# Keys turned in 32x32 blocks by VectorE and moved by DMA, in place of identity products on TensorE

## The edit

TensorE no longer transposes the keys of jobs 4 to 23, and ScalarE no longer copies them. For jobs 4 to 19 VectorE transposes the scaled keys in blocks of 32 x 32 into the buffer that held the raw keys, and SyncE issues 16 transfers of 32 partitions x 512 bytes from there back into the buffer of the scaled keys, so that each block lies at its tokens. The increment's products read that buffer. The raw keys of job `j + 2` are loaded at iteration `begin[j] + 3` where they were loaded at `begin[j] - 1`, since their buffer is in use until the transfers are done. Rows 96 to 127 of the key buffers are set to zero at the start by VectorE.

```diff
--- before.py
+++ after.py
@@ -145,7 +145,7 @@
             return 5 if j in (1, 3) else 2
 
         def k_bank(j):
-            return j % 2 if j < B else 4
+            return j % 2
 
         def y_bank(j):
             return (4, 7, 2, 5)[j] if j < B else 4
@@ -189,10 +189,10 @@
         def ps_h2(t):
             return ps[:, t % 5, :]
 
-        names = """set_up zeroed st_zeroed const_ready causal_ready
+        names = """set_up zeroed st_zeroed kt_zeroed const_ready causal_ready
             ft_exped ft_capped ft_logged sums_done m_ready
             exped inv_f scanned logged p_ready ends_kept kt_ready gp_ready qp_ready qt_ready pc_ready
-            kT_done kT_out a_done a_out y_done kv_done s_added s_ready
+            kT_done kT_out kT_turned a_done a_out y_done kv_done s_added s_ready
             mx_kept mx_out mx_in mx_reduced flag_ready
             fsel_zeroed f_set_up f_loaded f_ready fv_loaded fkv_ready fst_ready fw_ready fy_done fy_out
             fy_stored fx_in fx_hi fx_split fh_done fr_ready fwt_ready fg_hi fg_ready fg_used fo_out f2_stored
@@ -205,6 +205,7 @@
         f_in = [sem(f"f_in{i}") for i in range(2)]
         k_in = [sem(f"k_in{i}") for i in range(2)]
         q_in = [sem(f"q_in{i}") for i in range(3)]
+        kT_in = [sem(f"kT_in{i}") for i in range(2)]
         v_in = [sem(f"v_in{i}") for i in range(B)]
         ft_in = [sem(f"ft_in{i}") for i in range(B)]
         w_loaded = [sem(f"w_loaded{i}") for i in range(AHEAD)]
@@ -248,6 +249,14 @@
 
         def key_rows(j):
             return ktT[:, j % 2, :, :]
+
+        def turned(j):
+
+            return kb[:, j % 2, :, :].rearrange("p n t -> p (n t)").rearrange("p (b n c) -> p b n c", b=4, c=Q)
+
+        def key_blocks(j):
+
+            return kt[:, j % 2, :, :].rearrange("p n t -> p (n t)").rearrange("p (q n c) -> p q n c", q=4, c=Q)
 
         def v_rows(j):
             return gb[:, j - 2, :].rearrange("p (h c) -> p h c", c=DV) if j in (2, 3) else vb[:, j % 2, :, :]
@@ -297,8 +306,19 @@
             def load_k(j):
                 if j < NJ:
                     wait(sp, s_["kt_ready"], j - 1)
+                    if B <= j - 2 < NJ - B:
+                        sp.wait_ge(kT_in[j % 2], 256 * ((j - B) // 2))
                     sp.dma_start(kb[0:R, j % 2, :, :].rearrange("p n t -> p (n t)"),
                                  fkq[j][:, 1, :]).then_inc(k_in[j % 2], 16)
+
+            def move_keys(j):
+
+                if j < NJ - B:
+                    sp.wait_ge(s_["kT_turned"], j - B + 1)
+                    for quarter in range(4):
+                        for block in range(4):
+                            sp.dma_start(key_blocks(j)[Q * block:Q * block + Q, quarter, :, :],
+                                         turned(j)[Q * quarter:Q * quarter + Q, block, :, :]).then_inc(kT_in[j % 2], 16)
 
             def load_q(j):
                 if j < NJ:
@@ -355,9 +375,11 @@
                                  ob[:, d, at:at + n]).then_inc(s_["o2_stored"], 16)
 
             def iteration(k):
+                if (j := job(k, 1, 0)) is not None:
+                    move_keys(j)
                 if (j := job(k, -2, 2)) is not None:
                     load_f(j)
-                if (j := job(k, -1, 2)) is not None:
+                if (j := job(k, 3, 2)) is not None:
                     load_k(j)
                 if (j := job(k, 1, 2)) is not None:
                     load_q(j)
@@ -471,7 +493,8 @@
             def decayed_keys(j):
                 pool.wait_ge(k_in[j % 2], 16 * (j // 2 + 1))
                 pool.wait_ge(s_["scanned"], j - B + 1)
-                pool.wait_ge(s_["kT_done"], j - 1)
+                pool.wait_ge(s_["kT_done"], min(j - 1, B))
+                pool.wait_ge(s_["kv_done"], min(j - 1, NJ - B))
                 pool.wait_ge(s_["a_done"], j - 1)
                 k = halves(kt[0:R, j % 2, :, :])
                 m, raw = halves(mb[0:R, j % 2, :, :]), halves(kb[0:R, j % 2, :, :])
@@ -534,9 +557,7 @@
 
             def keys_out(j):
                 act.wait_ge(s_["kT_done"], j + 1)
-                if j >= B:
-                    act.wait_ge(s_["kv_done"], min(j - 1, NJ - B))
-                elif j >= 2:
+                if j >= 2:
                     act.wait_ge(s_["kv_done"], j - 1)
                 nc.scalar.activation(key_rows(j), ps_k(j), ACT.Copy).then_inc(s_["kT_out"], 1)
 
@@ -613,8 +634,6 @@
             def iteration(k):
                 if k % NF == 2 and NF < k < NT and k != SPLIT + 2:
                     x2_out(k // NF - 1)
-                if (j := job(k, 0, 0)) is not None:
-                    keys_out(j)
                 if (j := job(k, 1, -1)) is not None:
                     x1_hi(j)
                 if 0 <= k < NT:
@@ -730,6 +749,7 @@
             nc.vector.memset(parts[0:HC, :, 2, :], 0.0).then_inc(s_["st_zeroed"], 1)
             nc.vector.memset(parts[HC:P, :, 0, :], 0.0).then_inc(s_["st_zeroed"], 1)
             nc.vector.memset(st[:], 0.0).then_inc(s_["st_zeroed"], 1)
+            nc.vector.memset(kt[3 * Q:P, :, :, :], 0.0).then_inc(s_["kt_zeroed"], 1)
 
             def first_cap(j):
                 dve.wait_ge(s_["ft_exped"], j + 1)
@@ -738,6 +758,7 @@
             def first_keys(j):
                 dve.wait_ge(k_in[j % 2], 16 * (j // 2 + 1))
                 dve.wait_ge(s_["m_ready"], j + 1)
+                dve.wait_ge(s_["kt_zeroed"], 1)
                 wait(dve, s_["kT_done"], j - 1)
                 wait(dve, s_["a_done"], j - 1)
                 nc.vector.scalar_tensor_tensor(out=kt[0:R, j % 2, :, :], in0=mb[0:R, j % 2, :, :], scalar=BOUND,
@@ -774,6 +795,14 @@
                     nc.vector.tensor_tensor(new[lo:hi, :, half, :], raw[lo:hi, :, half, :], ones, ALU.mult)
                 later = causal[:, 1:3, :].unsqueeze(1).to_broadcast([P, NP, 2, HC])
                 nc.vector.tensor_tensor(new[:, :, 1::2, :], raw[:, :, 1::2, :], later, ALU.mult).then_inc(s_["a_out"], 1)
+
+            def keys_turned(j):
+
+                if j < NJ - B:
+                    dve.wait_ge(s_["kt_ready"], j + 1)
+                    dve.wait_ge(s_["a_done"], j + 1)
+                    blocks = kt[:, j % 2, :, :].rearrange("p n (b t) -> p n b t", t=Q)
+                    nc.vector.transpose(turned(j).rearrange("p b n c -> p n b c"), blocks).then_inc(s_["kT_turned"], 1)
 
             def queries(j):
                 dve.wait_ge(s_["p_ready"], j + 1)
@@ -873,6 +902,7 @@
                     state(j)
                     x1_lo(j)
                 if (j := job(k, 1, 0)) is not None:
+                    keys_turned(j)
                     mask(j)
                 if 0 <= k < NT:
                     g1_lo(k)
@@ -977,18 +1007,10 @@
         def _(pe):
             def keys(j):
                 pe.wait_ge(s_["kt_ready"], j + 1)
-                if j < B:
-                    pe.wait_ge(s_["p_ready"], j + 1)
-                    wait(pe, s_["kT_out"], j - 1)
-                else:
-                    pe.wait_ge(s_["xs_split"], j - 1 if j > B + 1 else 1)
-                if j == B:
-                    pe.wait_ge(s_["r1_ready"], 2)
-                if j == B + 1:
-                    pe.wait_ge(s_["kT_out"], B + 1)
-
+                pe.wait_ge(s_["p_ready"], j + 1)
+                wait(pe, s_["kT_out"], j - 1)
                 for n in (0, 2, 1, 3):
-                    if j < B and n % 2 == 1:
+                    if n % 2 == 1:
                         for at in (0, HC):
                             ins = nc.tensor.matmul(ps_k(j)[at:at + HC, n, :], kt[0:R, j % 2, n, HC - at:C - at], ident[0:R, 0:R],
                                                    start=True, stop=True, skip_group_check=True, tile_position=(0, at))
@@ -1035,9 +1057,7 @@
                 if j < 2:
                     pe.wait_ge(s_["p_ready"], j + 3)
                 elif j >= B:
-                    pe.wait_ge(s_["kT_out"], min(j + 2, NJ))
-                if j == NJ - 1:
-                    pe.wait_ge(s_["xs_split"], j)
+                    pe.wait_ge(s_["xs_split"], j if j > B else 1)
                 if s > 0:
                     pe.wait_ge(s_["s_ready"], j - B + 1)
                     for d, i, n, at in FROM_STATE:
@@ -1056,12 +1076,14 @@
                     pe.wait_ge(s_["kT_out"], j + 1)
                     pe.wait_ge(s_["a_out"], 3 if j < 2 else 4)
                 else:
+                    pe.wait_ge(kT_in[j % 2], 256 * ((j - B) // 2 + 1))
                     pe.wait_ge(s_["r1_ready"], begin[j + 1] + 1)
                 for n in range(NP):
                     for i in range(4):
                         lo, hi = Q * i, min(Q * i + Q, R)
+                        keys_t = key_rows(j)[:, n, lo:hi] if j < B else key_blocks(j)[:, i, n, 0:hi - lo]
                         v0, v1 = VALUES[i // 2]
-                        ins = nc.tensor.matmul(ps_kv(j)[lo:hi, n, :], key_rows(j)[:, n, lo:hi], v_rows(j)[:, 2 * n + i // 2, v0:v1],
```

(4 more changed lines are left out.)

## The computation

```python
# recurrence, with f = sigmoid(f_logit)
for t in range(768):
    state = f[:, :, t, :, None] * state + einsum('bhd,bhe->bhde', k[:, :, t], v[:, :, t])
    y[:, :, t] = einsum('bhd,bhde->bhe', q[:, :, t], state)
x = y.transpose(0, 2, 1, 3).reshape(3072, 384)
x = square(maximum(x @ moe_w_in, 0)) @ moe_w_out          # first layer
h = x @ moe2_w_in
out = (h * tanh(log1p(exp(h)))) @ moe2_w_out              # second layer
```

## Where the time went without the edit

| | before |
|---|---|
| median of 3 runs | 885.56 us (885.29 to 888.18) |
| span of the profiled execution | 882.5 us |
| TensorE busy | 873.4 us, 99% |
| VectorE busy | 596.8 us, 68% |
| ScalarE busy | 594.8 us, 67% |
| GpSimd busy | 61.4 us, 7% |
| keys, queries and gates of a job, 224 KB a load | 68 loads, 3.4 us from issue to landing |
| weights into `stage`, 384 KB a load | 24 loads, 3.1 us from issue to landing |
| DMA | 25,088 packets, 50.60 MB |

### Profiler output for the unedited kernel

One profiled execution on the slowest core, in us unless ns is written; L12 is line 12 of the kernel. 1 busy time (PEld: TensorE's weight loads), 2 busy tenths in 40 slices (PEclk: granted clock), 3 DMA queues, 4 the chain that ended last, 5 costly groups with the idle time before them and its releaser, 6 DMA issues.

```text
span 882.5 us, 16260 instructions
## 1 busy us (share of the span) xinstructions
PE 873.4 (99%) x6282; PEld 724.2 (82%) x6282; DVE 596.8 (68%) x1054; ACT 594.8 (67%) x1026; POOL 61.4 (7%) x71
## 2 busy tenths in 40 slices
PE   8999999999999999999999999999999999999998
PEld 7788888888888888888888888888888888888886
DVE  6978545455444444342244799999898898898886
ACT  6776564554546555544566887887887887877874
POOL 0222111111111111110000000000000000000000
PEclk9999999999999999999999999999999999999999
DMA  9654221122112111100232201101001001000101
GB/s 260 205 154 129 65 81 45 44 81 73 60 45 80 45 45 60 44 13 1 92 107 90 89 19 37 37 0 37 36 1 37 36 1 37 36 0 1 37 1 36
DMA packets 25088, 50.60 MB, mean 57 GB/s; under 512 B 2674, under 2 KB 3442, under 8 KB 25010
## 3 DMA queue, kind: packets, MB, share of 16 engines
q1 hardware_dynamic: 25010, 49.56, 17.8%
HBM read 40.11 MB, written 9.44 MB: 56 GB/s over the span
## 4 chain that ended last, share of the span: by engine, by line
PE 98%; DMA 1%; SPq 0%; issue 0%; ACT 0%; DVE 0%; ACTq 0%
PE ps L1074 45%; PE ps L1091 44%; PE ps L1048 2%; PE ps L1018 2%; PE ps L1044 2%; PE ps L996 1%; PE ps L1064 1%; DMA work<-fkq 1%; SPq L287 0%; PE ps L993 0%; PE ps L1002 0%; SPq L300 0%; DVE work L749 0%; ACT work L500 0%; ACT work L541 0%
## 5 line engine op out<-in xcount | busy, mean ns | idle before, releaser
L1074 PE MATMUL ps<-xs,w_hi 128*128 128x512 f32 x1152 | 359.1, 393 | 0.0
L1074 PEld LDWEIGHTS ps<-xs,w_hi 128*128 128x128 f32 x1152 | 213.0, 188 | 43.6 <-issue 0.2
L1091 PE MATMUL ps<-g_hi,w_lo 128*128 128x512 f32 x576 | 224.1, 389 | 0.0
L1074 PE MATMUL ps<-xs,w_lo 128*128 128x512 f32 x576 | 224.1, 389 | 0.0
L1091 PE MATMUL ps<-g_hi,w_hi 128*128 128x512 f32 x576 | 224.1, 389 | 0.0
L1091 PE MATMUL ps<-g_lo,w_hi 128*128 128x512 f32 x576 | 224.1, 389 | 0.0
L834 DVE TENSOR_TENSOR g_lo<-gb,g_hi 128x512 fp32r<-128x512 f32 x96 | 68.0, 708 | 214.4 <-ACT gb L567 214.4
L562 ACT ACTIVATE rb<-ps 128x512 f32<-128x512 f32 x96 | 57.3, 597 | 159.7 <-PE ps L1074 159.7
L1074 PEld LDWEIGHTS ps<-xs,w_lo 128*128 128x128 f32 x576 | 108.1, 188 | 22.7
L1091 PEld LDWEIGHTS ps<-g_lo,w_hi 128*128 128x128 f32 x576 | 108.1, 188 | 22.5
L1091 PEld LDWEIGHTS ps<-g_hi,w_lo 128*128 128x128 f32 x576 | 108.1, 188 | 22.4
(11 more groups left out here) (82 smaller groups left out, 747.6 us busy)
## 6 DMA issues: line engine op xcount, KB each, us to landing
work<-fkq SPq DMA_DIRECT2D x68, 224.0 KB, 3.4
stage<-w SPq DMA_DIRECT2D x24, 384.0 KB, 3.1
work<-v_tok SPq DMA_DIRECT2D x22, 256.0 KB, 3.7
x_scratch<-yo SPq DMA_DIRECT2D x6, 768.0 KB, 3.8
xs<-x_scratch SPq DMA_DIRECT2D x6, 768.0 KB, 4.8
out<-work SPq DMA_DIRECT2D x17, 256.0 KB, 2.1
yo<-w SPq DMA_DIRECT2D x8, 384.0 KB, 5.0
work<-f_tok SPq DMA_DIRECT2D x4, 224.0 KB, 3.7
```

Of the source, the lines that this page charges most:

```text
L1074: ins = nc.tensor.matmul(bank, w[:, f, k * P:(k + 1) * P], xs[:, half, part, k, :], start=k == 0 and i == 0, stop=k == KT - 1 and i == 2)
L1091: ins = nc.tensor.matmul(ps[:, 5 + d, :], w[:, f, cols], g[:, slot, :], start=f == 0 and i == 0, stop=f == NF - 1 and i == 2)
```

## Timing with the edit

Change in run time: +3.8%.

| | before | after |
|---|---|---|
| median | 886.07 us (885.29 to 888.18, 4 runs) | 919.61 us (915.62 to 923.21, 4 runs) |
| ratio after / before | | 1.0382, 95% interval 1.0361 to 1.0404 |
| span of the profiled execution | 882.5 us | 913.9 us |
| TensorE busy | 873.4 us | 874.0 us |
| mean granted clock of TensorE | 1.00 | 0.981 |

The change made the kernel 3.8% slower, 33.5 us. Lines have moved: scores are L1040 (were L1018), values L1068, increments L1086, products up L1096, products down L1113; the transposes of the keys on TensorE (were L996) are left for jobs 0 to 3 alone, now L1018.

What follows compares the result with a forecast made beforehand. TensorE was taken to bound the kernel; -8.2 (transposes) + 0.6 (zeroing) + 1.2 (job 6 stall) + 2.7 (job 8 stall) = -3.7 us gave 881.8 us, range 877.0 to 887.0.

Steps and rivals of the forecast that it cites:

- TensorE bounds the kernel, and the transposes cost it 20 x 0.39 = 7.8 us.: First layer: TensorE's work is 98% of the chain of waits; dropping 20 jobs' key transposes saves 7.8 us, perhaps 0.4 more.
- 16 issues take about 5 us.: SyncE, job 6: 16 transfer issues after the VectorE transpose need about 5 us, until 81; keys land at 83.
- The loads behind the issues.: Late weight loads behind SyncE's 16 issues may hold ScalarE and VectorE, lengthening job 6's stall of 0 to 3 us.
- the way to 888 us: Late weight loads delay VectorE in iterations 8 to 13; stalls grow to 3 and 6 us, another at job 7.
- A stall of 0 to 3 us at job 6 (1.2 in the sum) and 2 to 5 us at job 8 (2.7 in the sum).: Job 6's increment waits for moved keys; job 8's scores wait for raw keys issued behind job 7's 16 moves.
- From job 8 on there is room.: From job 8 on jobs lie four iterations apart, some 18 us, so the added transposes and transfers have room.
- Zeroing costs 0.6 us.: At the kernel's start, zeroing the key rows on VectorE may cost 0.6 us.
- The VectorE transpose takes 0.7 to 1.3 us.: VectorE's block transpose of a job's keys, estimated at 0.7 to 1.3 us from VectorE rows of a like size.

## Review

### Why the prediction was wrong

The forecast was 881.8 us, a little faster; measured were 919.6 us, 3.8% slower. The main cause: SyncE issues 16 small transfers a job at 0.65 us each, 10.5 us in a row, ahead of the weight loads of the same iteration. A tile's weights went out at 56.9 instead of 39.8 us, ScalarE waited 11.7 us for them in program order, the relu behind that was late, and the increment on TensorE, which needs the relu's PSUM bank, waited 8.4 us at job 4 and 8.0 us at job 5. With one transfer of the 16 the kernel took 877.6 us; with all 16, but issued behind the other loads of the iteration, 894.0 us.

Point by point:

- **TensorE bounds the kernel, and the transposes cost it 20 x 0.39 = 7.8 us.** Right. With one transfer of the 16 left the kernel was 7.7 us faster than before. In the changed kernel the stretch behind the scores of job 8 is 4.85 us shorter; 15 jobs' transposes are 5.85 us, less about 1 us of products at the lower clock at its beginning.
- **16 issues take about 5 us.** Wrong by a factor of two: 10.3 to 11.1 us. I took the shortest issue that I could find, one row of 0.4 KB in 0.287 us, for a lower bound and then summed with it as if it were the value. The issues of 16 KB from SBUF to SBUF took 0.591 us in the median, 0.65 us apart. It is a price for each transfer and not for each row: transfers of 16 partitions instead of 32 took 0.589 us. Issued by GpSimd, each took 0.498 us. The Trainium skill, page "DMA: Bandwidth & Descriptors", section "Rules for kernel authors", says to join many small transfers into one large, since under 64 KB one pays mostly overhead; the trace agrees as to the issue, for a 16 KB transfer cost SyncE 0.59 us and a 384 KB load of weights 0.43 us.
- **The loads behind the issues.** This is the step that failed most. The prediction named late weight loads only as what might make a stall "the more", and as the way to 888 us; its sum held nothing for them, and no stall at all at jobs 4 and 5. They are the largest part: 16.3 of 30.7 us of new idle time, all of it at jobs 4 and 5. Even with 8 transfers a job, whose issues last the 5 to 6 us that I had reckoned with, the kernel took 896.9 us, with waits for the relu of 4.6 us. I had gone through SyncE's queue for the keys of the job, and not for each load that stands behind the wait and the 16 issues, what it feeds, and when that is due.
- **A stall of 0 to 3 us at job 6 (1.2 in the sum) and 2 to 5 us at job 8 (2.7 in the sum).** The mechanisms were right: keys that land late at job 6, raw keys loaded late at job 8. Measured were 5.5 us at job 6, 2.7 us at job 7 and 5.2 us at job 8, 13.3 us in place of 3.9. With 8 transfers a job in place of 16 these waits were 6.1 us, so most of the difference is the length of the issues. With the transfers behind the other loads the waits for moved keys were 0.7, 3.4 and 6.5 us at jobs 4, 5 and 6, 10.6 us in all.
- **From job 8 on there is room.** Right. With moves from job 9 on the kernel took 878.9 us and showed no wait for transfers; cut into 32 transfers a job, 21 us of issues against 19.4 us between jobs, all 11 jobs waited and it took 952.6 us in its one run.
- **Zeroing costs 0.6 us.** Not settled. It takes 0.91 us and stands in the chain at the start, but done by GpSimd instead it left 878.1 against 878.3 us, in runs that spread over 2 to 3 us.
- **The VectorE transpose takes 0.7 to 1.3 us.** Right, 0.70 us.
- **Left out: the clock.** Each gap of 5 to 8 us was followed by slow products: 32 products of the scores took 1.55 us behind the first gap in place of 0.90 us, and the granted clock was 0.66 from 60 to 70 us, a mean of the levels 1.2 and 2.4 GHz, and 0.88 over the first 136 us. That is some 7.5 us, as much as the whole gain hoped for. The Trainium skill, page "TensorE: Matmul & The Clock Gate", section "Part 1: The HAM clock gate (the "warmup" mystery)", says that an idle TensorE falls back to the lower level; the trace agrees, the clock was 1.00 from 40 to 50 us, TensorE stood idle for 8.4 us up to 63.35 us, and behind that the clock was lower.

The ledger of the profiled spans: waits for the relu 16.3, for the moved keys 8.1, for the raw keys of job 8 5.2, other idle time 1.1, lower clock 7.5, transposes of jobs 4 to 8 -1.95, the rest of the run -4.85; together 31.4 us, 913.9 - 882.5.

What of it is argued and not run: that the lower clock follows from the gaps alone. Both were always seen together; in the profiled executions without such gaps the clock was 1.00, though a few other executions of the kernel before had a mean of 0.994 to 0.998, the longest of them 890.1 us.

### What to carry to other kernels

When work is moved to an engine that "has time", count its instructions one by one at the price of like ones, and then go through everything that stands behind them in that engine's program: what it loads, which engine waits for it in order, and what is due behind that. A load queue that is idle most of the time can still be the bottleneck: 10.5 us of issues at each of two jobs cost TensorE 16.3 us of waits, through two other engines' work. The same transfers cost nothing measurable where jobs lie 15 to 19 us apart and no weight load stands in the same iteration: used from job 7 on they gave 878.3 us, 0.7% faster than the kernel before (0.9926, interval 0.9910 to 0.9943), so a change should be tried stage by stage before it is dropped.

### What the hardware showed that I had not expected

- A 16 KB transfer within SBUF costs its issuer 0.59 us, more than a 384 KB load of weights in the same stretch (0.43 us), whether it has 32 rows or 16. Why it is more than the 0.287 us of a transfer of one row of 0.4 KB was not settled.
- GpSimd issued the same transfers in 0.498 us each, and they landed 1.6 us later in the median, against 1.8 us from SyncE.
- VectorE turned 64 blocks of 32 x 32 (4 down, 16 across) in one instruction of 128 x 512 elements in 0.70 us, the time of an ordinary operation of that size (0.69 us).
